# A single-core attention and mixture-of-experts kernel: the order of operand splits, quad sums and router rounds around the first expert

## The diff under test

In the first expert, the plain split of the weights of quad 3 stands behind quad 1 and no longer inside it, the mixed one inside quad 2 between its early sums; the operations on Y2 that stood between quads 1, 2 and 3 or behind them are called inside quads 2 and 3. `over_rows(0)` stays behind the exponential, which is called one operation sooner on ScalarE. In the first expert's down projection TensorE takes `sum_partitions(1)` and `(2)` one step sooner, and those of rounds 3 to 5 stand one group of tokens sooner than they did, and VectorE's rounds of the router are set between the output additions in another order. In the second expert, which is now written out on ScalarE as it was on VectorE, the plain and mixed splits for quad 3 stand in quads 1 and 2 and no longer in quads 0 and 1. `ETOT` lists one PSUM bank per round, and round 4's sum (counted from 0) goes to bank 4 and no longer to bank 3.

```diff
--- before.py
+++ after.py
@@ -234,7 +234,7 @@
         GATE_BANK = (2, 2, 6)
         lmax_ps = ps[0:1, 7 * 512:7 * 512 + 128]
         gmax_ps = ps[:, 7 * 512 + 128:7 * 512 + 129]
-        ETOT = [ps[:, b * 512:b * 512 + E] for b in (4, 3)]
+        ETOT = [ps[:, b * 512:b * 512 + E] for b in (4, 4, 4, 4, 4, 3, 3, 3)]
         Z_BANK, Q_BANK, W_BANK, D_BANK = (0, 1, 2, 0), 4, 5, (3, 6, 7)
 
         def gate_ps(pair):
@@ -945,17 +945,16 @@
 
             quad(0, 0, after=lambda: up_plain_hi(quad2(0, 2), 2))
             set_his(Y2, range(0, 2))
-            quad(0, 1, after=lambda: up_plain_hi(quad2(0, 3), 3), between=lambda: up_mixed_hi(quad2(0, 2), 2))
-            set_his(Y2, range(2, 3))
-            quad(0, 2, after=lambda: up_mixed_hi(quad2(0, 3), 3), chunks=False)
-            set_his(Y2, range(3, 4))
+            quad(0, 1, between=lambda: up_mixed_hi(quad2(0, 2), 2))
+            up_plain_hi(quad2(0, 3), 3)
+            quad(0, 2, chunks=False, between=lambda: up_mixed_hi(quad2(0, 3), 3), after=lambda: set_his(Y2, range(2, 3)))
             for slot in (2, 3):
                 act.wait_ge(staged[slot], stagings(slot, Y2, 7))
-            quad(0, 3, chunks=False)
+            quad(0, 3, chunks=False, between=lambda: set_his(Y2, range(3, 4)), after=lambda: set_his(Y2, range(4, 5)))
             hide12(quad2(0, 3), 3)
-            set_his(Y2, range(4, 6))
+            set_his(Y2, range(5, 6))
+            exp_logits()
             hide22(quad2(0, 3), 3)
-            exp_logits()
             set_his(Y2, range(6, 7))
             up_plain_hi(quad2(1, 0), 0)
             dn_chunk_hi(0, 4)
@@ -967,11 +966,16 @@
             for n in (1, 2):
                 up_plain_hi(quad2(1, n), n)
                 up_mixed_hi(quad2(1, n), n)
+            quad(1, 0)
+            quad(1, 1, after=lambda: up_plain_hi(quad2(1, 3), 3))
+            quad(1, 2, after=lambda: up_mixed_hi(quad2(1, 3), 3))
+            quad(1, 3, after=lambda: up_plain_hi(quad2(2, 0), 0))
+            down(1)
             for order in range(PAIRS):
                 i0 = E * order
                 if order:
                     expert(i0)
-                with act.Fori(1, E if order + 1 < PAIRS else E - 1) as e:
+                with act.Fori(1 if order else 2, E if order + 1 < PAIRS else E - 1) as e:
                     expert(i0 + e)
             expert(E * PAIRS - 1, last=True)
 
@@ -1305,9 +1309,9 @@
                 low22(u, 3)
                 low21(u, 3)
 
-            def outputs(i, e, order, last=False, before=lambda m: None, first=False):
+            def outputs(i, e, order, last=False, before=lambda m: None):
                 before(0)
-                if not last and not first:
+                if not last:
                     up_mixed_lo(quad2(i + 1, 0), 0)
                 add_out(i, e, order, 0)
                 add_out(i, e, order, 1)
@@ -1429,7 +1433,7 @@
             def over_tokens(r):
                 n = 7 * r + 4
                 dve.wait_ge(etot_ready, r + 1)
-                nc.vector.tensor_scalar(einv, ETOT[r >= 4], EPS, None, ALU.add).then_inc(sink, 1)
+                nc.vector.tensor_scalar(einv, ETOT[r], EPS, None, ALU.add).then_inc(sink, 1)
                 dve.wait_ge(sink, n + 1)
                 nc.vector.reciprocal(einv, einv).then_inc(sink, 1)
                 dve.wait_ge(sink, n + 2)
@@ -1441,9 +1445,23 @@
                 over_tokens(r)
                 over_rows(r + 1)
 
-            def router_in_down(m):
-                if m >= 2:
-                    round_of_router(m - 1)
+            def first_outputs():
+
+                round_of_router(1)
+                add_out(0, 0, 0, 0)
+                add_out(0, 0, 0, 1)
+                round_of_router(2)
+                up_plain_lo(quad2(1, 1), 1)
+                add_out(0, 0, 0, 2)
+                round_of_router(3)
+                up_mixed_lo(quad2(1, 1), 1)
+                add_out(0, 0, 0, 3)
+                round_of_router(4)
+                up_plain_lo(quad2(1, 2), 2)
+                round_of_router(5)
+                add_out(0, 0, 0, 4)
+                up_mixed_lo(quad2(1, 2), 2)
+                add_out(0, 0, 0, 5)
 
             def scale_first(m):
 
@@ -1461,25 +1479,22 @@
             quad(0, 0, after=lambda: up_plain_lo(quad2(0, 2), 2))
             set_low(Y2, 0)
             set_low(Y2, 1)
-            quad(0, 1, after=lambda: up_plain_lo(quad2(0, 3), 3), between=lambda: up_mixed_lo(quad2(0, 2), 2))
+            quad(0, 1, between=lambda: up_mixed_lo(quad2(0, 2), 2))
             copy_gate(2)
             max_over_rows()
-            set_t1(Y2)
-            set_low(Y2, 2)
-            quad(0, 2, after=lambda: (max_over_row(), up_mixed_lo(quad2(0, 3), 3)), chunks=False)
-            set_low(Y2, 3)
-            set_t2(Y2)
-            quad(0, 3, chunks=False)
+            up_plain_lo(quad2(0, 3), 3)
+            quad(0, 2, chunks=False, between=lambda: up_mixed_lo(quad2(0, 3), 3),
+                 after=lambda: (max_over_row(), set_t1(Y2), set_low(Y2, 2)))
+            quad(0, 3, chunks=False, between=lambda: (set_low(Y2, 3), set_t2(Y2)),
+                 after=lambda: (set_t3(Y2), set_low(Y2, 4)))
             low12(quad2(0, 3), 3)
             negate_max()
-            set_low(Y2, 4)
-            set_t3(Y2)
+            set_t4(Y2)
+            set_low(Y2, 5)
             make22(quad2(0, 3), 3)
-            set_low(Y2, 5)
-            set_t4(Y2)
-            low22(quad2(0, 3), 3)
             over_rows(0)
             set_low(Y2, 6)
+            low22(quad2(0, 3), 3)
             up_plain_lo(quad2(1, 0), 0)
             dn_chunk_lo(0, 4)
             dn_chunk_lo(0, 5)
@@ -1488,13 +1503,12 @@
             up_mixed_lo(quad2(1, 0), 0)
             dn_chunk_lo(0, 6)
             dn_chunk_lo(0, 7)
-            outputs(0, 0, 0, before=router_in_down, first=True)
-            quad(1, 0, after=lambda: up_plain_lo(quad2(1, 3), 3))
-            round_of_router(5)
-            quad(1, 1, after=lambda: up_mixed_lo(quad2(1, 3), 3))
+            first_outputs()
+            quad(1, 0)
             round_of_router(6)
-            quad(1, 2)
+            quad(1, 1, after=lambda: up_plain_lo(quad2(1, 3), 3))
             over_tokens(ROUNDS - 1)
+            quad(1, 2, after=lambda: up_mixed_lo(quad2(1, 3), 3))
             quad(1, 3, after=lambda: up_plain_lo(quad2(2, 0), 0))
             down(1, 1, 0, before=scale_ahead)
             for order in range(PAIRS):
@@ -1717,7 +1731,7 @@
 
             def sum_partitions(r):
                 pe.wait_ge(esum_ready, r + 1)
-                nc.tensor.matmul(ETOT[r >= 4], ones, esum, start=True, stop=True).then_inc(etot_ready, 1)
+                nc.tensor.matmul(ETOT[r], ones, esum, start=True, stop=True).then_inc(etot_ready, 1)
 
             def turn_max():
                 pe.wait_ge(gate_consts, 3)
@@ -1742,15 +1756,16 @@
                 sum_partitions(0)
                 for m in range(3):
                     down_part(0, m, (2,))
+                sum_partitions(1)
                 for m in range(3):
                     down_part(0, m, (3,))
-                sum_partitions(1)
+                sum_partitions(2)
                 for m in range(3, 2 * SUB):
                     out_bank_free(0, m)
                     for n in range(QUADS):
                         down_part(0, m, (n,))
-                        if (m, n) in ((3, 2), (4, 2), (5, 1)):
-                            sum_partitions(m - 1)
+                        if (m, n) in ((3, 2), (4, 1), (5, 0)):
+                            sum_partitions(m)
 
             pe.wait_ge(ident_made, 2)
             turn(0)
@@ -1805,9 +1820,10 @@
             quad(set_b, quad2(0, 3), 3, lambda p: spread_max() if p == 6 else None)
             first_down()
             pe.wait_ge(out_done, 4)
-            for n in range(3):
-                quad(set_b, quad2(1, n), n, lambda p: sum_partitions(5 + n) if p == 6 else None)
-            quad(set_b, quad2(1, 3), 3)
+            for n in range(2):
+                quad(set_b, quad2(1, n), n, lambda p: sum_partitions(6 + n) if p == 6 else None)
+            for n in range(2, QUADS):
+                quad(set_b, quad2(1, n), n)
             pe.wait_ge(sink, 7 * ROUNDS)
             down(1)
             for order in range(PAIRS):
```

## What the kernel has to compute

```python
def _moe2_ref(x, w_gate, w1, w2):          # N, D, E, F = 2304, 512, 8, 1024
    logits = x @ w_gate
    logits = logits - logits.max()
    P = np.exp(logits)
    for _ in range(8):
        P /= P.sum(1, keepdims=True) + 1e-09
        P /= P.sum(0, keepdims=True) + 1e-09
        P *= N / E
    out = np.zeros((N, D), dtype=np.float32)
    for e in range(E):
        h = np.maximum(x @ w1[e], 0.0)
        ye = h @ w2[e]
        out += P[:, e:e + 1] * ye
    return out
```

## Baseline

| what | value |
|---|---|
| median of 3 runs | 1999.14 us (1998.01 to 1999.16) |
| profiled execution, its own time | 2001.92 us |
| its span in the profile | 2000.2 us |
| TensorE (PE) busy | 1957.3 us, 98% |
| VectorE (DVE) busy | 1240.0 us, 62% |
| ScalarE (ACT) busy | 855.2 us, 43% |
| GpSimd (POOL) busy | 627.7 us, 31% |
| mean granted TensorE clock | 0.999 of full speed |

### One profiled run, no edit

How to read it: one execution, slowest core, us unless ns; L and a number is a source line. 1 busy time by engine, 2 the same in 40 slices (tenths; PEclk the granted TensorE clock), 3 DMA queues, 4 the chain that set the end, 5 groups by cost and what they waited for, 6 DMA issues and landing times.

```text
span 2000.2 us, 31797 instructions
## 1 busy us (share of the span) xinstructions
PE 1957.3 (98%) x11251; PEld 1800.4 (90%) x11251; DVE 1240.0 (62%) x1893; ACT 855.2 (43%) x1545; POOL 627.7 (31%) x829
## 2 busy tenths in 40 slices
PE   7899999999889999999999999999999999999999
PEld 6799999999789889998889988999888998899988
DVE  6887787887775456554565545655545655555553
ACT  5755555555443334433344333444334433344431
POOL 6612212112233333333333333333333333333330
PEclk9999999999999999999999999999999999999999
DMA  9622222233422122221522212222152221222211
GB/s 202 139 64 64 64 64 64 64 127 127 158 74 68 59 63 73 73 73 52 199 80 74 74 52 65 73 72 73 60 191 79 75 73 52 73 70 72 71 61 42
DMA packets 118203, 167.79 MB, mean 84 GB/s; under 512 B 33392, under 2 KB 66672, under 8 KB 118128
## 3 DMA queue, kind: packets, MB, share of 16 engines
q1 hardware_dynamic: 98288, 113.42, 19.3%
q0 software_dynamic: 18240, 52.97, 8.1%
q10 hardware_dynamic: 1600, 0.39, 0.1%
HBM read 151.01 MB, written 15.73 MB: 83 GB/s over the span
## 4 chain that ended last, share of the span: by engine, by line
PE 79%; DVE 7%; ACT 4%; DMA 3%; issue 3%; POOL 2%; SPq 1%; ACTq 0%; DVEq 0%; POOLq 0%
PE ps L1565 12%; PE ps L1567 12%; PE ps L1566 12%; PE ps L1692 12%; PE ps L1693 12%; PE ps L1691 12%; DMA up_raw<-in_moe_w 2%; PE ps L1638 2%; PE ps L1639 2%; PE ps L1640 2%; DVE up_lo L1078 1%; DVE up_lo L1083 1%; ACT up_hi L729 1%; POOL up_raw L613 1%; DMA up_raw<-in_moe_w_in 1%
## 5 line engine op out<-in xcount | busy, mean ns | idle before, releaser
L1565 PE MATMUL ps<-set_b,up_hi 128*128 128x384 f32 x1456 | 489.9, 336 | 13.0 <-DVE kept L1105 7.5
L1567 PE MATMUL ps<-set_b,up_lo 128*128 128x384 f32 x1456 | 487.8, 335 | 0.0
L1566 PE MATMUL ps<-set_b,up_hi 128*128 128x384 f32 x1456 | 487.7, 335 | 0.0
L588 POOL DMA_DIRECT2D up_raw<-in_moe_w x276 | 199.8, 728 | 454.3 <-DVE up_lo L1083 422.5
L1565 PEld LDWEIGHTS ps<-set_b,up_hi 128*128 128x128 f32 x1456 | 273.9, 188 | 18.9 <-DVE kept L1105 8.7
L1566 PEld LDWEIGHTS ps<-set_b,up_hi 128*128 128x128 f32 x1456 | 273.8, 188 | 3.0
L1567 PEld LDWEIGHTS ps<-set_b,up_lo 128*128 128x128 f32 x1456 | 273.8, 188 | 0.0
L1298 DVE SCALAR_TENSOR_TENSOR acc<-ps,P,acc 128x512 f32<-128x512 f32 x126 | 94.6, 751 | 281.8 <-PE ps L1693 281.8
L725 ACT ACTIVATE up_hi<-up_raw 128x768 fp32r<-128x768 f32 x120 | 101.2, 843 | 370.8 <-DMA up_raw<-in_moe_w 318.3
L1691 PE MATMUL ps<-dn,h 128*128 128x512 f32 x576 | 224.6, 390 | 1.5 <-DVE dn L1088 1.5
L1693 PE MATMUL ps<-dn_hi,h_lo 128*128 128x512 f32 x576 | 225.1, 391 | 0.0
(11 more groups left out here) (134 smaller groups left out, 3416.0 us busy)
## 6 DMA issues: line engine op xcount, KB each, us to landing
dn_raw<-in_moe_w SPq DMA_DIRECT2D x192, 256.0 KB, 2.7
up_raw<-in_moe_w POOLq DMA_DIRECT2D x92, 256.0 KB, 3.1
up_raw<-in_moe_w POOLq DMA_DIRECT2D x184, 128.0 KB, 2.8
dn_raw<-in_moe_w_out SPq DMA_DIRECT2D x48, 256.0 KB, 2.7
xs<-ring SPq DMA_DIRECT2D x28, 384.0 KB, 3.0
set_b<-xs SPq DMA_DIRECT2D x12, 768.0 KB, 5.6
up_raw<-in_moe_w_in SPq DMA_DIRECT2D x24, 256.0 KB, 2.7
up_raw<-in_moe_w_in SPq DMA_DIRECT2D x48, 128.0 KB, 2.8
```

What stands on the lines that cost most here:

```text
L588: pool.dma_start(up_raw[:, at * 256:at * 256 + width].rearrange("p (k f) -> p k f", f=128), w1_v[ds(e, 1), :, kt, f * 128:(f + 1) * 128].r ...
L1565: nc.tensor.matmul(dst, ah, bh, start=first and kt == 0, stop=False, skip_group_check=True)
L1566: nc.tensor.matmul(dst, ah, bl, start=False, stop=False, skip_group_check=True)
L1567: last = nc.tensor.matmul(dst, al, bh, start=False, stop=kt == 1, skip_group_check=True)
```

## Forecast, written ahead of the run

TensorE, busy nearly without a gap outside 490 to 590 us, was taken to bound the kernel. 4.7 + 2 - 0.5 = 6.2 us off 1999.1 gave 1992.9 us, predicted as 1993, range 1989 to 1998 us.

## Timing with the edit

About level: a run takes 0.4% less time than it did.

| | before | after |
|---|---|---|
| median | 1998.58 us (1995.63 to 1999.86, 6 runs) | 1988.98 us (1987.49 to 1993.0, 6 runs) |
| profiled execution, own time and span | 2001.92, 2000.2 us | 1988.14, 1986.5 us |
| TensorE busy | 1957.3 us | 1952.4 us |
| VectorE busy | 1240.0 us | 1242.0 us |

The ratio is 0.996, with a 95% interval of 0.9949 to 0.9971: about 8.0 us less by the ratio, between 5.8 and 10.2; the two medians differ by 9.6 us. L763 is ScalarE's copy of P5 (`keep_p5`), for which P3 waits.

A forecast was written before the change was run, and what follows sets the result against it.

The forecast's parts named there:

- That only the waits in one stretch can be won: From 490 to 590 us: only TensorE's waits there can be given back, the four largest causes 10.7 us, 0.54% of the run.
- The C12 waits, 4.7 us: Both experts' quads: two waits on the sum behind a split waiting for its weight load, longest 2.8 us, all counted as gone.
- The C22 waits, 3.4 us: Same quads: waits on the sum behind additions and operand set splits, which move inside the quads; 2 us counted as gained.
- The router's new order: First down projection: round 1 ahead of the first output addition, named only in the way to slower; no gain counted.
- The feared wait of the fourth down group on its bank: First down projection: the bank is freed later; with the third quad's chain, some 4 us each, about 2001 us.
- The waits that were to stay: Down weights' splits, 1.5 us, stay behind the router's round; the mixed split's 1.1 us stays or grows a little.
- New waits, 0.5 us: Third quad's mixed split closely follows its plain split, and first sums over partitions are asked for sooner: may cost 0.5 us.

## Review

### Why the prediction was right, and where its sum was not

**Main cause.** The kernel became about 8 us faster (ratio 0.996, interval 0.9949 to 0.9971; medians 1998.58 and 1988.98 us) because TensorE no longer waits for the C12 and C22 sums that VectorE made late, in the first expert's last quads and in the second expert's quads. TensorE's waits there fell from 11.4 to 4.6 us, and that stretch from 97.23 to 89.18 us. Three parts carry it, each shown by taking it alone or away, in four profiled executions whose clock stayed at full speed in that stretch: the new order of the first expert's quads alone made the stretch 3.0 us shorter (94.23 us, ratio 0.9984); with the second expert's splits one quad later as well it was 5.4 us shorter (91.85 us, ratio 0.9974); the router's new order made the last 2.7 us. The sizes of the parts rest on one profiled execution each, and a stage can scatter by 1 us; the ratios alone can't tell the parts apart, as their intervals overlap.

**That only the waits in one stretch can be won: right.** The prediction took TensorE as busy nearly without a gap elsewhere. No matmul was removed, and all that could be traced to the change lies between 490 and 595 us.

**The C12 waits, 4.7 us, gone: right in size, half wrong in its reading.** The wait of 2.75 us in the second expert was indeed a split behind a load of 4.23 us and ahead of the sum. With that split alone moved the wait was gone and the second expert's quads took 31.65 us for 34.31; with all of the change but that, it was 2.79 us. In the first expert the prediction pointed at a load of 4.32 us. That was the load for quad 2, which the change doesn't move. The wait of 1.97 us came from the next load, of 2.8 us, for quad 3. The Trainium skill, "PSUM — Partial Sum Buffer", section "Engine vs sequencer instructions", says that the queues of ScalarE, VectorE and GpSimd are strictly first in, first out. The trace agrees: the C12 sum started right behind the split at 571.65 us although TensorE had by then done three more products and had waited for it since 569.5 us, and VectorE stood idle for 3.60 us ahead of the split. The rows of the kernel before are, from its chain, the load of 2.8 us for quad 3, then TensorE's two waits on the C12 sum, and VectorE's split and sum in the second expert:

```profile
500.04 2.79 DMA up_raw<-in_moe_w
...
506.26 0.44 PE L1565 MATMUL ps<-set_b,up_hi 128*128 128x384 f32 x1 [1.97 <-DVE kept L1105]
...
572.25 0.44 PE L1565 MATMUL ps<-set_b,up_hi 128*128 128x384 f32 x1 [2.75 <-DVE kept L1105]
...
570.22 1.51 DVE L1078 TENSOR_TENSOR up_lo<-up_raw,up_hi 128x768 fp32r<-128x768 f32 x1 [3.60 <-ACT up_hi L725]
571.65 0.54 DVE L1105 TENSOR_TENSOR kept<-ps,kept 128x384 f32<-128x384 f32 x1
```

**The C22 waits, 3.4 us, of which 2 were counted: mis-sized.** All 3.4 us went. The prediction put them down to the operand sets alone. That was so for 1.34 us, which went when only the set work was moved into the quads. One of 1.01 us stood behind the late C12 sum and the router's round after it, and went with the moved splits. The third, also 1.01 us, stood behind a whole router round of 2.4 us between the second expert's quads 1 and 2. It was still there, 1.00 us, with the first expert's order alone, 0.45 us with the second expert's splits alone, and away when the router's order was changed together with the first expert's. The end of the round, the C22 sum and the wait, in the kernel before:

```profile
582.85 0.44 DVE L1426 TENSOR_REDUCE misc<-P 128x8 f32<-128x144 f32 x1
...
584.13 0.57 DVE L1111 TENSOR_TENSOR kept<-ps,kept 128x384 f32<-128x384 f32 x1
...
584.75 0.44 PE L1565 MATMUL ps<-set_b,up_hi 128*128 128x384 f32 x1 [1.01 <-DVE kept L1111]
```

**The router's new order counted for nothing but a risk: this step failed.** In the prediction it was named only as a place where new waits might come. Taking it back cost 2.7 us of the 8 (91.85 against 89.18 us), 2.4 of them in the second expert's quads (32.11 against 29.74 us): without the full round the C22 sum and the mixed split come sooner, and the C11 sum of the second expert's quad 0 starts 3.5 us after the quad's begin, not 4.4, which takes 0.9 us from the wait on ScalarE's copy of the product P5 (1.47 against 0.55 us). That wait was 0.66 us in the profiled execution of the kernel before and 1.15 to 1.47 us in the other five kernels with the router's old order. The feared wait of the fourth down group on its bank is in no row; the whole first down projection took 38.07 us against 38.34.

**The waits that were to stay: right in sum, not in place.** Those on the down weights' splits were 1.5 and are 1.4 us. The one on the mixed split was 1.1 and is 1.2 us, but it is another: the one in the first expert is gone, and one came in the second expert, where the mixed split was moved to quad 2, just ahead of the quad that needs it.

**New waits, 0.5 us: too small.** The mixed split inside the first expert's quad 2 waits for GpSimd's sums, as was said, but it is ScalarE's part of it that TensorE feels: the copy of P5 stands behind it, and the product P3, which needs that copy, waits 1.45 us. That wait was there in each kernel that had the new order of the first quads (1.46, 1.45 and 1.43 us) and in neither kernel in which only one piece of it was moved.

**The sum.** 6.2 us were forecast, 1992.9 us. By waits alone 6.8 came (11.4 - 4.6): 1.4 more on the C22 sums, 0.8 less for the larger new waits, and small differences. The stretch is 8.05 us shorter, because a stop costs more than its idle time. The ratio, 8.0 us less, agrees with the stretch. The median, 1988.98 us, lies on the lower edge of the range that was given, 1989 to 1998 us; the terms above had set it too high. A part of the distance between the medians may be the clock outside the stretch (last section), which the prediction left out.

### To carry to other kernels

On an engine that works strictly in order, put what may wait for a load, or a long chain of small operations, behind the short sum that the bottleneck waits for, and check the slower helper engine for the same thing, since one such wait moved from VectorE to ScalarE here. Follow each wait back to the operation that stood ahead of its releaser: three waits on the C22 sum had three different causes here, and the prediction named only one. Compare stages by the starts of the same matmuls; whole times that scatter over 0.5%, as those of the kernel before did, hide single moves worth 0.1%. And repeat the profile where a stage decides: one stage differed by 1 us between two executions of the same order.

### What the hardware showed beyond that

A stop of TensorE costs more than the idle time shown. Ahead of one, after the change, starts are 1.57 us apart (573.84 to 575.41 us) with 1.23 us of idle; back to back they are 0.17 us apart, and after the stop the first distance is 0.28. That is 1.40 + 0.11 = 1.51 us lost, 0.28 more than the idle. Some 0.17 us of it is the way of counting: a record lasts 0.34 us while back to back the next one starts after 0.17, and the idle time counts from the record's end. There were ten stops before and five after, which makes an estimate of 1.4 us if all cost as much as this one, and 6.8 + 1.4 = 8.2 us against the 8.05 measured.

Some waits were followed by a stretch at half clock (1.2 of 2.4 GHz). In single executions the granted clock fell to 0.50 to 0.54 after, or soon after, waits of 1.45, 1.96, 2.76 and 2.82 us, for about 3.4 us in three cases and 6.8 us in the last, and the matmuls there started 0.15 us further apart. The kernel with the router's order taken back had such a stretch after a wait of 2.58 us at 1006.9 us, outside the stages. After waits of 2.75, 2.79 and 2.97 us in other executions, and of 1.43, 1.45 and 1.46 us, the clock stayed at full speed, so the length of the last wait alone doesn't decide it. The kernel before, in its profiled execution, where the last pair of tiles begins:

```profile
1508.09 0.44 PE L1565 MATMUL ps<-set_b,up_hi 128*128 128x384 f32 x1 [1.96 <-DVE kept L1105]
...
1510.01 0.52 PE L1565 MATMUL ps<-set_b,up_hi 128*128 128x384 f32 x1
```

The Trainium skill, "TensorE: Matmul & The Clock Gate", section "What's actually happening", describes a gate that sets the array's clock to half or full by how busy it has lately been; the rows agree, in that each such stretch follows idle time. The two kernels with a single move, whose first stages were shorter but whose times were not below that of the kernel before (1.0004 and 0.9998), both had such a stretch in their profiled execution. So had other kernels, the one before among them, and the mean granted clock of every execution tells more. For the kernel with the plain split alone it was 0.996 to 0.998 in all ten executions, 0.9973 on average, against 0.9983 for the 31 of the kernel before beside it. A granted clock lower by 0.001 over 2000 us is 2 us, by estimate; that is about what this move had won in the first stage (2.3 us). For the kernel with the operand sets alone it was 0.9979, the same as for the kernel before beside it, so the clock doesn't explain its time.

With the whole change the mean was 0.9993 over six executions, and 0.9981 over all 50 of the kernel before in the experiments. By the same estimate that is about 2 us, outside the stretch of 8.05 us, in which the clock stayed at full speed in both. The two together make 10 us, at the upper end of the interval (5.8 to 10.2 us); how much the clock really gave isn't shown, as these executions were not taken side by side.
